# Greedy routing search: the count products hold the threshold comparisons and stream the 64 columns of the choice

## The chip, the cores and the metric

One core of a Trainium2 chip runs the whole program. The metric is the device time of one execution in microseconds; the kernel before is given as the median of three executions. The profile is of one further execution, taken by the hardware profiler.

## What is computed

A gated linear recurrence over 20224 rows of 256 (four sequences of 5056), then a layer of eight experts with a greedy, capacity-bound assignment, then a layer of eight experts with the best expert of each token. The part that matters here is the greedy assignment: all (token, expert) scores are taken in falling order, and a token goes to an expert while that expert has room for 2528 tokens.

```python
def _moe_ref(x, w_gate, w1, w2):
    N, D = x.shape
    E = w_gate.shape[1]
    cap = N // E
    logits = x @ w_gate
    order = np.argsort(-logits.flatten())
    for idx in order:
        tok, e = (int(idx) // E, int(idx) % E)
        if assigned[tok] >= 0 or counts[e] >= cap:
            continue
        assigned[tok] = e
        counts[e] += 1
    for e in range(E):
        mask = assigned == e
        out[mask] = np.maximum(x[mask] @ w1[e], 0.0) @ w2[e]
```

## The kernel before, in words

The program has three stages. `scan_stage` computes the recurrence and the scores. `route_and_experts` finds the greedy assignment and runs the first expert layer. `experts_top1` runs the second.

The assignment is not made token by token. It goes in phases k = 0 to 7, and each closes an expert. In a phase every open token bids for its best open expert, and the kernel looks for the bid level at which the first expert is full. It does so by rounds of a 17-way search: T = 16 thresholds are laid over the interval, and for every threshold and every expert it counts the tokens that choose the expert and bid at least the threshold. Four rounds (`TRIED`) are made in each of the phases 0 to 6, so 28 in all; three more rounds follow in a branch only if an expert would get too many, and in the profiled execution that branch is not taken. Phase 7 needs no search.

The tokens lie as 128 partitions by NG = 160 columns. `column` (L613, bf16, 128 x 20 groups x 8 experts x Q = 8) is 1 where a token chooses an expert. Each round does this:

- VectorE's `above_piece` (L1283) compares the bids with the 16 thresholds into `above` (L614, bf16, 128 x 16 x 160), in two pieces of half the columns (four in phase 0). One piece compares 16 x 80 = 1280 elements of a partition.
- TensorE's `count_piece` (L925) makes 20 matmuls, one for each group of 8 columns, which add up in one PSUM region. The stationary operand is the group's 64 columns of `column`, the moving one its 16 x 8 = 128 columns of `above`, so the sum `cP` (L723) has 64 rows (expert, q) and 128 columns (threshold, q). The second half of the 20 waits for the second piece.
- VectorE's `spread_counts` (L1289) multiplies `cP` with a table `diag` that keeps the entries in which both q agree, adds over q (`part_cnt`), and multiplies with a table `esel` so that each of the 64 partitions holds its count in the place of its expert (`spread`, 64 x 128).
- TensorE's `all_counts` (L934) adds `spread` over its 64 partitions with a matmul against a matrix of ones, so that every partition has all 8 x 16 counts (`allP`). It is in fp32, and the program makes two instructions of it.
- VectorE's `filled` and `next_round` find the highest threshold that fills an expert and set the next 16 thresholds.

Phase 0 runs alone, ahead of the first expert. The phases 1 to 6 run beside the matmuls of the experts 0 to 5, by an order written out by hand: an expert has five blocks of up to 512 tokens with eight slots each, so 40 slots n. In each slot TensorE does `down` of an earlier part (12 matmuls, three groups of four, the third of which reads `m_hl`), then what `beside` (L1054) has for the slot, then `up` (L1025; six matmuls in groups of two). VectorE does `low` (L1477, which makes `m_hl` out of what ScalarE's relu left) and then what its own `beside` (L1519) has. Round r has its pieces of `above` in the slots 6 + 3r and 7 + 3r, its count products in slot 7 + 3r, and spread, `all_counts` in slot 8 + 3r. Below, the rounds of a phase are called A, B, C and D; their count products stand in the slots 7, 10, 13 and 16. Each engine works off its own list in order, so whatever VectorE has queued ahead of a piece of `above` delays it, and a wait of TensorE for that piece delays all matmuls behind it.

`products` (L984) is a later step of each phase that the change doesn't touch. It makes 20 matmuls too, with 128 stationary columns and 40 moving ones, both bf16; it serves for comparison. `mask_by_expert` uses `diag` and `esel` in the branch that is not taken.

Of the kernel before, what the change touches and what calls it, by code (L numbers as in the profile page):

```python
# [21 lines left out]
ALU = mybir.AluOpType  # L22
# [4 lines left out]
BF16 = mybir.dt.bfloat16  # L27
# [3 lines left out]
P = 128  # L31
D = 256
DH = D // P
E = 8
# [12 lines left out]
NG = E * SLOTS // P  # L47
# [9 lines left out]
T = 16  # L57
# [9 lines left out]
Q = 8  # L67
# [30 lines left out]
def pieces(k, r):  # L98

    return 4 if k == 0 and r < TRIED else 2  # L100
# [71 lines left out]
def constants_dve(dve, c, k):  # L172

    st = Steps(dve, k.dve_made)
# [22 lines left out]
    st.do(dve.tensor_scalar(c.esel[:], c.rowf[0:E * Q, 0:E], k.kf[0:E * Q, 1:2], None, ALU.is_equal))  # L197
    st.do(dve.tensor_scalar(c.diag[:], k.rf[0:E * Q, 1, 0:T * Q], k.kf[0:E * Q, 0:1], None, ALU.is_equal))
# [309 lines left out]
def allocate(nc, ctx):  # L508
    c = Consts()
# [13 lines left out]
    c.esel = sb("esel", [E * Q, E])  # L523
# [3 lines left out]
    c.diag = sb("diag", [E * Q, T * Q])  # L527
# [64 lines left out]
def route_and_experts(nc, c, src, w1, w2, w_gate2, w1_next, w2_next, dst):  # L592

    m = "m1_"
# [5 lines left out]
    with ExitStack() as ctx:  # L600
# [6 lines left out]
        bid = sb("bid", [P, NG])  # L607
# [6 lines left out]
        above = sb("above", [P, T, NG], BF16)  # L614
# [25 lines left out]
        part_q = sb("part_q", [E * Q, T, Q])  # L640
        part_cnt = sb("part_cnt", [E * Q, T])
        spread = sb("spread", [E * Q, E, T])
# [80 lines left out]
        cP = bank[0:E * Q, 0:T * Q]  # L723
# [195 lines left out]
        def _(pe):  # L919
            groups = NG // Q  # L920

            def columns(q):
                return column[:, q, :, :].rearrange("p e n -> p (e n)")

            def count_piece(k, r, p):  # L925

                per = groups // pieces(k, r)
                pe.wait_ge(above_ready, above_made(k, r, p))
                for q in range(p * per, (p + 1) * per):
                    mm = pe.matmul(cP, columns(q), above[:, :, q * Q:(q + 1) * Q], start=(q == 0), stop=(q == groups - 1))  # L930
                if p == pieces(k, r) - 1:
                    mm.then_inc(counted, 1)

            def all_counts(k, r):  # L934
                pe.wait_ge(part_ready, k * ROUNDS + r + 1)
                pe.matmul(allP.rearrange("p e t -> p (e t)"), c.ones[0:E * Q, :], spread[:].rearrange("m e t -> m (e t)"),
                          start=True, stop=True).then_inc(summed, 1)
# [296 lines left out]
        def _(dve):  # L1234
# [48 lines left out]
            def above_piece(k, r, p):  # L1283
                w = NG // pieces(k, r)
                here = slice(p * w, (p + 1) * w)
                dve.tensor_tensor(above[:, :, here], bid[:, here].unsqueeze(1).to_broadcast([P, T, w]),
                                  thr[:].unsqueeze(2).to_broadcast([P, T, w]), ALU.is_ge).then_inc(above_ready, 1)

            def spread_counts(k, r):  # L1289
                dve.wait_ge(counted, k * ROUNDS + r + 1)  # L1290
                ph.do(dve.tensor_tensor(part_q[:].rearrange("m t q -> m (t q)"), cP, c.diag[:], ALU.mult))
                ph.do(dve.tensor_reduce(part_cnt[:], part_q[:], AX.X, ALU.add))
                dve.tensor_tensor(spread[:], part_cnt[:].unsqueeze(1).to_broadcast([E * Q, E, T]),
                                  c.esel[:].unsqueeze(2).to_broadcast([E * Q, E, T]), ALU.mult).then_inc(part_ready, 1)
# [27 lines left out]
            def mask_by_expert(n):  # L1322

                dve.wait_ge(mask_counted, n + 1)
                ph.do(dve.tensor_tensor(mask_q[:], qP, c.diag[:, 0:Q], ALU.mult))
                ph.do(dve.tensor_reduce(mask_cnt[:], mask_q[:], AX.X, ALU.add))
                dve.tensor_scalar(mask_row[:], c.esel[:], mask_cnt[:], None,
                                  ALU.mult).then_inc(mask_row_ready, 1)
# [666 lines left out]
```

## Time and profile before

| | us |
|---|---|
| median of 3 executions | 2360.68 (2358.7 to 2362.45) |
| the profiled execution, its own time | 2364.76 |
| its span, first to last instruction | 2363.0 |
| scores and recurrence, about | 0 to 185 |
| phase 0 of the search, up to the first expert | 185 to 265 |
| eight experts of the first layer | 265 to 1352 |
| second layer | 1375 to 2363 |

Over the span the matmuls are busy for 95%, VectorE for 58%, GpSimd for 41%, ScalarE for 35%. In the rows below PE is TensorE's matmul, PEld its weight load, DVE VectorE, ACT ScalarE, POOL GpSimd. A matmul's operands are given as stationary rows*columns and then moving rows x columns, so 128*64 128x128 is a matmul with 64 stationary and 128 moving columns. Matmuls overlap, so the busy time of a group says less than the distance from its start to the start of what follows.

### The profile page before, as it was taken

The numbers are of one execution on the slowest core, as the hardware profiler recorded it, in microseconds if no ns is written. First come the engines' busy times: TensorE is split into PE (matmuls) and PEld (weight loads), VectorE is DVE, ScalarE is ACT, GpSimd is POOL, SyncE is SP. The second block draws the span as 40 slices with busy tenths as digits, with TensorE's granted clock in tenths as the row PEclk, the third lists the DMA queues.
The fourth block names the chain that finished last, engine by engine and source line by source line (L and its number), as shares of the span: only waits on it lengthen the run. The fifth ranks groups of instructions, "written<-read, shape, count | busy, mean of one in ns | idle before, by whom it ended". The sixth has DMA issues, their size and how long they took to land. (4 is left out here: it accounts for less than half of the span.)

```text
span 2363.0 us, 51858 instructions
## 1 busy us (share of the span) xinstructions
PE 2250.3 (95%) x18040; PEld 2120.8 (90%) x18041; DVE 1374.1 (58%) x3360; ACT 822.8 (35%) x2027; POOL 977.7 (41%) x1060
## 2 busy tenths in 40 slices
PE   8983899999999999999999889999999999999999
PEld 7882789888898988889898779999999999999998
DVE  7987777777867787686645443433343333333333
ACT  4540324242332424233333223333333333333333
POOL 6871224333333433333323353545353535335333
PEclk9995799999999999999999989999999999999999
DMA  8984121121212112121221131212121211211111
GB/s 267 328 305 161 49 70 45 38 73 36 75 43 64 50 41 72 37 73 42 80 76 43 46 109 45 72 48 80 42 80 44 80 45 52 71 45 43 41 46 41
DMA packets 86191, 182.95 MB, mean 77 GB/s; under 512 B 14318, under 2 KB 50929, under 8 KB 86066
## 3 DMA queue, kind: packets, MB, share of 16 engines
q0 software_dynamic: 31872, 85.58, 11.7%
q1 hardware_dynamic: 40722, 82.34, 10.5%
q10 hardware_dynamic: 13472, 13.37, 1.6%
q8 instruction: 77, 1.26, 0.2%
q14 instruction: 48, 0.39, 0.1%
HBM read 118.94 MB, written 64.13 MB: 77 GB/s over the span
## 5 line engine op out<-in xcount | busy, mean ns | idle before, releaser
L1931 DVE SCALAR_TENSOR_TENSOR m_hl<-m_hP,m_hh 128x256 fp32r<-128x256 f32 x664 | 281.8, 424 | 519.3 <-ACT m_hh L1891 519.3
L1891 ACT ACTIVATE m_hh<-m_hP 128x256 fp32r<-128x256 f32 x664 | 255.7, 385 | 501.2 <-PE m_hP L1844 500.8
L1170 ACT ACTIVATE m_hh<-m_hP 128x512 fp32r<-128x512 f32 (+1 forms) x320 | 189.9, 594 | 599.6 <-PE m_hP L1032 598.4
L887 POOL DMA_INDIRECT y_rows<-spare,m_dest x164 | 176.9, 1078 | 522.0 <-DVE m_dest L1517 416.2
L1477 DVE SCALAR_TENSOR_TENSOR m_hl<-m_hP,m_hh 128x512 fp32r<-128x512 f32 (+1 forms) x320 | 218.2, 682 | 272.7 <-ACT m_hh L1170 269.1
L877 POOL DMA_INDIRECT spare<-h_rows,m_idx x164 | 196.4, 1198 | 56.7 <-issue 37.5
L1783 POOL DMA_INDIRECT xg<-y_rows,m_idx x168 | 165.7, 987 | 101.5 <-POOL m_idx L1779 70.6
L1794 POOL DMA_INDIRECT out_dram<-m_rows,m_dest x166 | 166.7, 1004 | 50.6 <-issue 50.6
L1779 POOL COPY m_idx<-rows_i 128x2 int32 (+1 forms) x84 | 15.5, 185 | 389.8 <-ACT m_meta L1895 361.1
L1844 PE MATMUL m_hP<-xh,w_0h 128*128 128x256 f32 x656 | 131.8, 282 | 6.5 <-issue 6.5
L1855 PE MATMUL m_yP<-w_1h,m_hh 128*128 128x256 f32 x672 | 137.3, 286 | 0.0
L1844 PE MATMUL m_hP<-xh,w_1h 128*128 128x256 f32 x672 | 134.2, 281 | 2.0 <-issue 2.0
L1855 PE MATMUL m_yP<-w_1h,m_hl 128*128 128x256 f32 x672 | 134.4, 281 | 0.0
L1855 PE MATMUL m_yP<-w_0h,m_hh 128*128 128x256 f32 x656 | 134.2, 286 | 0.0
L1855 PE MATMUL m_yP<-w_1l,m_hh 128*128 128x256 f32 x672 | 133.6, 280 | 0.0
L1844 PE MATMUL m_hP<-xh,w_1l 128*128 128x256 f32 x672 | 133.4, 280 | 0.0
L1844 PE MATMUL m_hP<-xl,w_1h 128*128 128x256 f32 x672 | 133.4, 280 | 0.0
L1855 PE MATMUL m_yP<-w_0h,m_hl 128*128 128x256 f32 x656 | 131.1, 281 | 0.0
L1844 PE MATMUL m_hP<-xh,w_0l 128*128 128x256 f32 x656 | 130.9, 281 | 0.0
L1844 PE MATMUL m_hP<-xl,w_0h 128*128 128x256 f32 x656 | 130.9, 281 | 0.0
L1855 PE MATMUL m_yP<-w_0l,m_hh 128*128 128x256 f32 x656 | 130.4, 280 | 0.0
L438 POOL TENSOR_SCALAR fg<-sig,lbc,lb 128x512 f32<-128x512 f32 (+1 forms) x80 | 117.2, 1473 | 30.5 <-ACT sig L360 27.6
(314 smaller groups left out, 5701.7 us busy)
## 6 DMA issues: line engine op xcount, KB each, us to landing
spare<-in_moe_w_dram SPq DMA_DIRECT2D x32, 1024.0 KB, 6.9
f_in<-in_f_logit_dram SPq DMA_DIRECT2D x39, 512.0 KB, 5.8
x_in<-in_x_dram SPq DMA_DIRECT2D x39, 512.0 KB, 5.1
h_rows<-rows ACTq DMA_DIRECT2D x25, 512.0 KB, 5.8
h_rows<-spare SPq DMA_DIRECT2D x14, 512.0 KB, 6.2
xg<-y_rows,m_idx POOLq DMA_INDIRECT x168
out_dram<-m_rows,m_dest POOLq DMA_INDIRECT x166, 2.4
spare<-h_rows,m_idx POOLq DMA_INDIRECT x164
```

What stands on the lines that cost most here:

```text
L438: pool.tensor_scalar(fg[:, b, d, 0:nt * P], sig[:, d, 0:nt * P], lbc[:, d:d + 1], lb[:, d:d + 1], ALU.mult, ALU.add).then_inc(fg_ready, 1)
L877: pool.indirect_dma_start(xg[:, k, :], None, src[:, :], bass.IndirectOffsetOnAxis(ap=idx[:, k:k + 1].bitcast(U32), axis=0)).then_inc(gathe ...
L887: pool.indirect_dma_start(dst[:, :], bass.IndirectOffsetOnAxis(ap=dest[:, k:k + 1].bitcast(U32), axis=0), rows[(i - 1) % 2][:, k, 0:ROW].b ...
L1170: act.activation(hh[f % 2][:, tokens(i)], hP[f % 2][:, tokens(i)], ACT.Relu).then_inc(hh_ready, 1)
L1477: dve.scalar_tensor_tensor(out=hl[f % 2][:, tokens(i)], in0=hP[f % 2][:, tokens(i)], scalar=0.0, in1=hh[f % 2][:, tokens(i)].bitcast(F32), ...
L1779: pool.tensor_copy(idx[:], c.rows_i[:, bass.ds(i * T2, T2)]).then_inc(idx_ready, 1)
L1783: pool.indirect_dma_start(xg[:, k, :].bitcast(I32), None, src[:, :], bass.IndirectOffsetOnAxis(ap=idx[:, k:k + 1].bitcast(U32), axis=0)).t ...
L1794: pool.indirect_dma_start(dst[:, :], bass.IndirectOffsetOnAxis(ap=dest[:, k:k + 1].bitcast(U32), axis=0), rows[:, k, :], None, bounds_chec ...
L1844: mm = pe.matmul(hP[f % AHEAD], c.w1_s[b][s][:, d, f * P:(f + 1) * P], x[:, d, :], start=(q == 0), stop=(q == len(terms) - 1))
L1855: mm = pe.matmul(yP[k], h[f % AHEAD][:, k * P:(k + 1) * P], c.w2_s[b][s][:, f, 0:D], start=(f == 0 and q == 0), stop=(f == FC - 1 and q == 2))
L1891: act.activation(hh[f % AHEAD][:], hP[f % AHEAD], ACT.Relu).then_inc(hh_ready, 1)
L1931: dve.scalar_tensor_tensor(out=hl[f % AHEAD][:], in0=hP[f % AHEAD], scalar=0.0, in1=hh[f % AHEAD][:].bitcast(F32), op0=ALU.max, op1=ALU.su ...
```

## The change

The two operands of the count products change places. `above` becomes the stationary operand, in a layout that keeps the 128 columns (threshold, q) of a group together; the 64 columns of `column` become the moving one. So `cP` has 128 rows (threshold, q) and 64 columns (expert, q); `part_q` and `part_cnt` have 128 partitions and half as many columns, `spread` has 128 partitions. The table `esel` (by expert) is replaced by `tsel` (by threshold), `diag` gets the new shape, and the matrix of ones in `all_counts` is used with all its 128 rows. VectorE's comparison writes the new layout, in the same pieces of 1280 elements, from patterns with runs of 8. Waits, pieces, slots and the number of instructions stay.

```diff
--- before.py
+++ after.py
@@ -194,8 +194,8 @@
     st.do(dve.tensor_copy(k.rf[:, 1, 0:T * Q], k.rm[:, 1, 0:T * Q]))
     st.do(dve.tensor_scalar(c.dsel[:], c.rowf[:, 0:E], k.kf[:, 0:1], None, ALU.is_equal))
     st.do(dve.tensor_scalar(c.sel[:], k.rf[0:E * Q, 0, :], k.kf[0:E * Q, 1:2], None, ALU.is_equal))
-    st.do(dve.tensor_scalar(c.esel[:], c.rowf[0:E * Q, 0:E], k.kf[0:E * Q, 1:2], None, ALU.is_equal))
-    st.do(dve.tensor_scalar(c.diag[:], k.rf[0:E * Q, 1, 0:T * Q], k.kf[0:E * Q, 0:1], None, ALU.is_equal))
+    st.do(dve.tensor_scalar(c.tsel[:], c.rowf[:, 0:T], k.kf[:, 1:2], None, ALU.is_equal))
+    st.do(dve.tensor_scalar(c.diag[:], k.rf[:, 1, 0:E * Q], k.kf[:, 0:1], None, ALU.is_equal))
     st.do(dve.memset(c.ones_b[:], 1.0))
     for n in range(ROUNDS):
         st.do(dve.memset(c.shrink[:, n:n + 1], float((T + 1.0) ** -(n + 1))))
@@ -520,11 +520,11 @@
     c.part1 = sb("part1", [P, 1])
     c.dsel = sb("dsel", [P, E])
     c.sel = sb("sel", [E * Q, P])
-    c.esel = sb("esel", [E * Q, E])
+    c.tsel = sb("tsel", [P, T])
     c.ones_b = sb("ones_b", [P, P], BF16)
     c.shrink = sb("shrink", [P, ROUNDS])
     c.emin_full = sb("emin_full", [P, E, NG], BF16)
-    c.diag = sb("diag", [E * Q, T * Q])
+    c.diag = sb("diag", [P, E * Q])
 
     c.score_s = sb("score_s", [P, E, TPC + NG])
     c.score = c.score_s[:, :, TPC:TPC + NG]
@@ -611,7 +611,7 @@
         first_s = sb("first_s", [P, NG], BF16)
         top4 = sb("top4", [P, E // 2, NG], BF16)
         column = sb("column", [P, NG // Q, E, Q], BF16)
-        above = sb("above", [P, T, NG], BF16)
+        above = sb("above", [P, NG // Q, T, Q], BF16)
         sure = sb("sure", [P, NG], BF16)
         edge = sb("edge", [P, NG], BF16)
         c_edge = sb("c_edge", [P, E, NG], BF16)
@@ -637,9 +637,9 @@
         pen = sb("pen", [P, E])
         need = sb("need", [P, E])
         thr = sb("thr", [P, T])
-        part_q = sb("part_q", [E * Q, T, Q])
-        part_cnt = sb("part_cnt", [E * Q, T])
-        spread = sb("spread", [E * Q, E, T])
+        part_q = sb("part_q", [P, E, Q])
+        part_cnt = sb("part_cnt", [P, E])
+        spread = sb("spread", [P, E, T])
         fills = sb("fills", [P, E, T])
         nfill_e = sb("nfill_e", [P, E])
         nfill = sb("nfill", [P, ROUNDS])
@@ -720,7 +720,7 @@
         tP = ps("tP", [P, CH])
         first_tP = (tP[:], yP[:, 1, :])
         bank = ps("bank", [P, CH])
-        cP = bank[0:E * Q, 0:T * Q]
+        cP = bank[:, 0:E * Q]
         foundP = bank[:, 0:2 * TILES].rearrange("p (a n) -> p a n", a=2)
         qP = bank[0:E * Q, 0:Q]
         allP = bank[:, 128:128 + E * T].rearrange("p (e t) -> p e t", e=E)
@@ -927,13 +927,13 @@
                 per = groups // pieces(k, r)
                 pe.wait_ge(above_ready, above_made(k, r, p))
                 for q in range(p * per, (p + 1) * per):
-                    mm = pe.matmul(cP, columns(q), above[:, :, q * Q:(q + 1) * Q], start=(q == 0), stop=(q == groups - 1))
+                    mm = pe.matmul(cP, above[:, q, :, :].rearrange("p t n -> p (t n)"), columns(q), start=(q == 0), stop=(q == groups - 1))
                 if p == pieces(k, r) - 1:
                     mm.then_inc(counted, 1)
 
             def all_counts(k, r):
                 pe.wait_ge(part_ready, k * ROUNDS + r + 1)
-                pe.matmul(allP.rearrange("p e t -> p (e t)"), c.ones[0:E * Q, :], spread[:].rearrange("m e t -> m (e t)"),
+                pe.matmul(allP.rearrange("p e t -> p (e t)"), c.ones[:], spread[:].rearrange("m e t -> m (e t)"),
                           start=True, stop=True).then_inc(summed, 1)
 
             def all_ends(q, cols):
@@ -1281,17 +1281,19 @@
                                                op0=ALU.add, op1=ALU.min))
 
             def above_piece(k, r, p):
-                w = NG // pieces(k, r)
+                w = NG // Q // pieces(k, r)
                 here = slice(p * w, (p + 1) * w)
-                dve.tensor_tensor(above[:, :, here], bid[:, here].unsqueeze(1).to_broadcast([P, T, w]),
-                                  thr[:].unsqueeze(2).to_broadcast([P, T, w]), ALU.is_ge).then_inc(above_ready, 1)
+                dve.tensor_tensor(above[:, here, :, :],
+                                  bid[:].rearrange("p (g q) -> p g q", q=Q)[:, here, :].unsqueeze(2).to_broadcast([P, w, T, Q]),
+                                  thr[:].unsqueeze(1).unsqueeze(3).to_broadcast([P, w, T, Q]),
+                                  ALU.is_ge).then_inc(above_ready, 1)
 
             def spread_counts(k, r):
                 dve.wait_ge(counted, k * ROUNDS + r + 1)
-                ph.do(dve.tensor_tensor(part_q[:].rearrange("m t q -> m (t q)"), cP, c.diag[:], ALU.mult))
+                ph.do(dve.tensor_tensor(part_q[:].rearrange("m e q -> m (e q)"), cP, c.diag[:], ALU.mult))
                 ph.do(dve.tensor_reduce(part_cnt[:], part_q[:], AX.X, ALU.add))
-                dve.tensor_tensor(spread[:], part_cnt[:].unsqueeze(1).to_broadcast([E * Q, E, T]),
-                                  c.esel[:].unsqueeze(2).to_broadcast([E * Q, E, T]), ALU.mult).then_inc(part_ready, 1)
+                dve.tensor_tensor(spread[:], part_cnt[:].unsqueeze(2).to_broadcast([P, E, T]),
+                                  c.tsel[:].unsqueeze(1).to_broadcast([P, E, T]), ALU.mult).then_inc(part_ready, 1)
 
             def filled(k, r):
                 dve.wait_ge(summed, k * ROUNDS + r + 1)
@@ -1322,9 +1324,9 @@
             def mask_by_expert(n):
 
                 dve.wait_ge(mask_counted, n + 1)
-                ph.do(dve.tensor_tensor(mask_q[:], qP, c.diag[:, 0:Q], ALU.mult))
+                ph.do(dve.tensor_tensor(mask_q[:], qP, c.diag[0:E * Q, 0:Q], ALU.mult))
                 ph.do(dve.tensor_reduce(mask_cnt[:], mask_q[:], AX.X, ALU.add))
-                dve.tensor_scalar(mask_row[:], c.esel[:], mask_cnt[:], None,
+                dve.tensor_scalar(mask_row[:], c.tsel[0:E * Q, 0:E], mask_cnt[:], None,
                                   ALU.mult).then_inc(mask_row_ready, 1)
 
             def accept(k):
```

## Rows read from the trace of the kernel before

**Rows 1.** Busy time by stretch: us, then each engine's busy us (instructions), clock, DMA, GB/s.

```profile
185.00:262.00 77.00, 34.71 (x305) 27.24 (x306) 60.82 (x152) 12.70 (x23) 13.68 (x30) 0.51 0.41 134
...
405.00:545.00 140.00, 139.38 (x1078) 124.51 (x1077) 102.97 (x266) 46.87 (x99) 48.56 (x46) 1.00 0.17 54
```

**Rows 2.** Waits of TensorE, 262 to 1352 us: us in total, times, longest.

```profile
PE m_hP L1032 <- DVE m_hl L1477: 3.8, 6, 0.7
```

**Rows 3.** Lines 930 (counts), 989 (products): duration ns min/median/max, first and last start, forms.

```profile
L930 PEld LDWEIGHTS m_bank<-m_above,m_column x560: 106/110/178, 197.2 to 1020.4; 128*64 128x64 bf16 x187
L930 PE MATMUL m_bank<-m_above,m_column x560: 219/219/317, 197.2 to 1020.4; 128*64 128x128 bf16 x187
...
L989 PEld LDWEIGHTS m_bank<-m_hit_row,spare x1280: 96/97/118, 237.9 to 1156.7; 128*128 128x128 bf16 x183
L989 PE MATMUL m_bank<-m_hit_row,spare x1280: 179/181/216, 237.9 to 1156.8; 128*128 128x40 bf16 x183
```

**Rows 4.** Timeline, round A of phase 2: start, us, engine, line, operation, names, shape, count.

```profile
428.10 1.54 DVE L1286 TENSOR_TENSOR m_above<-m_bid,m_thr 128x1280 bf16<-128x1280 f32 x1
...
428.94 0.67 PE L1044 MATMUL m_yP<-w_1h,m_hl 128*128 128x264 f32 x4
...
429.54 1.30 PE L930 MATMUL m_bank<-m_above,m_column 128*64 128x128 bf16 x20
...
431.35 0.63 PE L1032 MATMUL m_hP<-xh,w_1l 128*128 128x512 f32 x2
```

**Rows 5.** Timeline, TensorE, a slot with nothing between down and up.

```profile
310.23 0.65 PE L1044 MATMUL m_yP<-w_0h,m_hl 128*128 128x264 f32 x4
...
311.18 0.40 PE L1032 MATMUL m_hP<-xh,w_0l 128*128 128x512 f32 x1
```

**Rows 6.** Timeline, TensorE, a slot with the 20 products.

```profile
354.58 0.64 PE L1044 MATMUL m_yP<-w_0h,m_hl 128*128 128x264 f32 x4
355.06 0.68 PE L989 MATMUL m_bank<-m_hit_row,spare 128*128 128x40 bf16 x20
...
356.13 0.63 PE L1032 MATMUL m_hP<-xh,w_0l 128*128 128x512 f32 x2
```

**Rows 7.** Timeline, TensorE, a slot with all_counts.

```profile
434.65 0.64 PE L1044 MATMUL m_yP<-w_1h,m_hl 128*128 128x264 f32 x4
435.24 0.49 PE L936 MATMUL m_bank<-m_spread,ones 64*128 64x128 f32 x2
...
436.22 0.63 PE L1032 MATMUL m_hP<-xh,w_1l 128*128 128x512 f32 x2
```

**Rows 8.** Timeline, TensorE in the first stage: fp32 matmuls with 128 stationary columns.

```profile
100.52 2.02 PE L334 MATMUL rP<-ident_wg,h 128*128 128x136 f32 x16
```

**Rows 9.** Timeline, round B: the second piece of above, the count products.

```profile
440.45 1.48 DVE L1286 TENSOR_TENSOR m_above<-m_bid,m_thr 128x1280 bf16<-128x1280 f32 x1
...
441.54 1.30 PE L930 MATMUL m_bank<-m_above,m_column 128*64 128x128 bf16 x20
```

**Rows 10.** Timeline, the same in rounds C and D.

```profile
450.95 1.49 DVE L1286 TENSOR_TENSOR m_above<-m_bid,m_thr 128x1280 bf16<-128x1280 f32 x1
...
452.76 1.30 PE L930 MATMUL m_bank<-m_above,m_column 128*64 128x128 bf16 x20
...
462.87 1.48 DVE L1286 TENSOR_TENSOR m_above<-m_bid,m_thr 128x1280 bf16<-128x1280 f32 x1
...
463.80 1.35 PE L930 MATMUL m_bank<-m_above,m_column 128*64 128x128 bf16 x20
```

**Rows 11.** Timeline, phase 0, second round: the last piece's products, then VectorE.

```profile
208.73 0.50 PEld L930 LDWEIGHTS m_bank<-m_above,m_column 128*64 128x64 bf16 x5 [0.23 <-DVE m_above L1286]
209.51 0.28 DVE L1291 TENSOR_TENSOR m_part_q<-m_bank,diag 64x128 f32<-64x128 f32 x1 [0.83 <-PE m_bank L930]
```

**Rows 12.** Timeline, VectorE ahead of phase 0: flat patterns, then runs of 8.

```profile
189.85 0.80 DVE L1257 TENSOR_TENSOR m_ranked_s<-m_is_best_s,emin_full 128x1280 bf16<-128x1280 bf16 x1
...
191.85 0.82 DVE L1263 TENSOR_TENSOR m_column<-m_ranked_s,m_first_s 128x1280 bf16<-128x1280 bf16 x1
```

## The prediction

> **What bounds the kernel now.** I read the busy time by stretch first. In one expert of the first layer TensorE is busy for 139.38 of 140 us, VectorE for 102.97; ahead of the first expert, in phase 0, TensorE has 34.71 of 77 us and VectorE 60.82, at a granted clock of 0.51, that is mostly at 1.2 GHz [rows 1]. Then the waits: over all eight experts TensorE waited for VectorE's `m_hl` 6 times, 3.8 us in total [rows 2], once in each of the six experts with a search (it falls into the branch behind the fourth round). So in phases 1 to 6 each microsecond of TensorE's own work counts as long as VectorE's data comes in time, and in phase 0 the chain runs through VectorE, with TensorE as a link. The second layer isn't touched.
>
> Then the timeline, for what the steps of the search cost TensorE there. Busy times mislead here, so I take the distance from the start of the last four matmuls of `down` to the start of the second pair of `up`. With nothing between it is 311.18 - 310.23 = 0.95 us [rows 5]. With the count products it is 431.35 - 428.94 = 2.41 [rows 4], so they cost 1.46 us. With the 20 `products` it is 356.13 - 354.58 = 1.55 [rows 6], a cost of 0.60. With the two instructions of `all_counts` it is 436.22 - 434.65 = 1.57 [rows 7], a cost of 0.62.
>
> Two things make 1.46 out of 20 matmuls. One is the pitch: 20 in 1.30 us of which the last takes 0.219 is 57 ns each for 128 columns [rows 3, 4]; `products` have 26 ns for 40 columns, (0.68 - 0.18)/19 [rows 3, 6]. The other is the edges. The first count starts 0.60 us behind the start of the last group of `down` (429.54 - 428.94), the first product 0.48 behind (355.06 - 354.58); what is left over beyond 20 pitches is 1.46 - 1.14 = 0.32 for the counts and 0.60 - 0.52 = 0.08 for the products. The counts load 64 columns, `all_counts` 64 rows, where their neighbours load 128 by 128. `all_counts` shows the same: fp32 matmuls with 128 by 128 stationary and 136 moving columns take at most 2.02/16 = 0.126 us each, and some 0.116 if the last one alone is given 0.28 [rows 8], so two should cost about 0.23, not 0.62. I read from this that going into the 64-wide form and out of it costs TensorE 0.24 us around the counts and 0.39 around `all_counts`. After the change both are 128 by 128.
>
> **The change, part by part.**
>
> *Count products in phases 1 to 6.* Stationary 128 columns, moving 64. The nearest row is `products`: 0.60 us for 20 matmuls with 128 stationary bf16 columns. The 24 further columns add between nothing (26 ns may be a floor that doesn't depend on columns) and, on a line from 40 to 128 columns, 24 x 31/88 = 8.5 ns each, 0.17 us for 20. Half of 57 is 28, so I take 2.5 ns, 0.05 us: 0.65 us instead of 1.46, a gain of 0.81 (0.69 to 0.86).
>
> *`all_counts` in phases 1 to 6.* 0.23 instead of 0.62, a gain of 0.39. Bounds: nothing, if what I call edges belongs to the fp32 matmul itself, to 0.39.
>
> *What of it lasts, round by round.* The gain is lost where VectorE's second piece of `above` comes too late, since half of the products wait for it. About 0.09 us of the edge lies ahead of the first product, so that starts sooner by this; ten products then take 0.28; a piece is seen 0.05 us after its end.
> - A: products from 429.45, second half wanted at 429.73; the piece ends at 428.10 + 1.54 = 429.64 [rows 4]. No wait: 0.81. Behind it `all_counts`: 0.39.
> - B: VectorE works without a pause from the `low` behind A's products to this piece, so the piece comes only as much sooner as VectorE's own steps get shorter, 0.12 us (below): 441.93 - 0.12 + 0.05 = 441.86. TensorE, ahead by the 0.39 of `all_counts` and the edge, begins at 441.54 - 0.48 = 441.06 and wants it at 441.34 [rows 9]. It waits 0.52, and of 0.81 there is 0.29 left. Behind it 0.39.
> - C: VectorE has waited for TensorE between, so the reckoning starts anew. Piece at 452.44 + 0.05; products from 452.76 - 0.48 = 452.28, second half wanted at 452.56 [rows 10]. No wait: 0.81 and 0.39.
> - D: piece at 464.35 + 0.05; products from 463.71, second half wanted at 463.99: a wait of 0.41, against 0.05 before (this round's products already take 1.35 and not 1.30 us) [rows 10]. 0.45 left, and 0.39.
>
> Sum of a phase: 0.81 + 0.29 + 0.81 + 0.45 + 4 x 0.39 = 3.92 us. I take the other five phases to be like this one. Six phases: 23.5 us.
>
> *Phase 0.* Here VectorE waits 0.83 us for the last five products, at 1.2 GHz: from 208.73 to 209.47, so 0.74 [rows 11]. With half the columns four pitches of 0.107 become 0.053 and the last product is a little shorter: 0.27 us. The first round has other VectorE work in that place, so three rounds: 0.8 us. TensorE stands still before each of these steps, so no edges are gained.
>
> *VectorE's own steps.* The multiply with `diag` reads 64 columns and not 128, at 128 partitions and not 64. It takes 0.28 us now [rows 11]; half as wide it is between 0.14 and 0.28. I take 0.06 us for it and as much for the reduction behind it, 0.12 a round; the last multiply keeps its 128 columns. In phase 0 four times, 0.5 us; elsewhere it is hidden, but for the 0.12 that I used in B. Phase 0 gives 1.3 us; as the first expert begins at the low clock, where the same work takes about twice as long, part of it goes if the clock rises at the same moment as before: 1.1 (0.6 to 3, if the rise moves).
>
> *The comparison itself.* Same 1280 elements, fp32 in, bf16 out, now in runs of 8. The nearest row with runs of 8 on both sides is `column`, 0.82 us, against 0.80 for the same count of elements in flat patterns [rows 12]. So I take no change. It is bf16, though, and no row shows fp32 in such a pattern: between 0 and 0.1 us more a piece. 0.1 would cost 0.2 in B and less in the other rounds, with D's one piece, some 0.5 us a phase and 4 us in all with phase 0.
>
> *The tables.* Two constants at the start, one with 8 columns more, one with 64 fewer: below 0.1 us. The branch is not taken.
>
> Sum: 23.5 + 1.1 = 24.6 us. The profiled execution took 2364.76 us (span 2363.0), so it would take 2340.2; it lies 4.1 us above the median 2360.68, and the gain is the same there: 2336.1.
>
> **The rivals.**
>
> *Only the columns count.* If the edges are not a matter of the 64-wide form, `all_counts` stays and a round gains 20 x 29 ns = 0.58. Then A and C keep 0.58, B meets its piece almost in time (0.54) and D keeps 0.25: 1.95 us a phase, 11.7 in six, 12.8 with phase 0: 2348. For it: no row shows a 64-wide matmul among 64-wide ones. Against it: two kinds of 64-wide steps, one by rows and one by columns, both cost too much in the same place, and `products` don't.
>
> *VectorE gives nothing back.* If the pieces that end late in B and D wait less than I reckon (VectorE's chain moves with TensorE more than I see), all 24 rounds gain 1.20: 28.8 + 1.1 = 29.9, 2331.
>
> *The weight load becomes the bound* (slower). Twice the columns are loaded per matmul. If a load of 128 bf16 columns is paced as an fp32 one, 0.116 us [rows 8], 20 products cost 2.32 + 0.08 = 2.40 instead of 1.46: 24 x 0.94 = 22.6 us lost, 24 x 0.39 = 9.4 and 1.1 won, 12 us slower: 2373. It decides from a pitch of 90 ns on. Against it: the loads of 128 bf16 columns in `products` take 97 ns and follow each other at 26, those of 64 columns 110 [rows 3]. For it: `products` read every second element, the change reads neighbours; no row has just this load.
> The Trainium skill has a rule for this in "TensorE: Matmul & The Clock Gate", section "LDWEIGHTS (loading the stationary operand)": a load takes its columns divided by 1.2 ns, which is 53 ns for 64 and 107 for 128. By that rule a round would lose some 0.8 us on its products, and the kernel would take about 2370. The trace doesn't agree: 128 columns at a pitch of 26 ns.
>
> *No change.* The count products get shorter and TensorE waits for `above` by as much in every round. For it: B and D. Against it: A and C have their pieces in time, and TensorE, not VectorE, is full. 2359.
>
> **How the numbers follow.** Chances: forecast 0.66 (2333 to 2341), only the columns 0.14, VectorE gives nothing back 0.10, no change 0.05, weight load or a dearer comparison 0.05. The range reaches over the first three with the bounds of the pitch, of the comparison and of the clock's rise: 2329 to 2350. Within 0.2% (4.7 us, about what a measurement of this kernel can tell from no change): 0.05; slower 0.05; faster 0.90.
>
> **What would show it.** `products`-like pitch: line 930 with 128*128 128x64 and 20 in about 0.75 us. Distance from the last `down` group to the second `up` pair 1.60 with the counts in A and C, 1.9 to 2.1 in B and D with TensorE waiting for `m_above` inside the group; 1.18 with `all_counts`, and its shape 128*128. Pieces of `above` at 1.48 us. An expert with a search shorter by 3.9 us, phase 0 by 1.3. If `above` takes over 1.6 us, or the distance with `all_counts` stays at 1.57, the sum is wrong at that term.

## The result

The changed kernel took 2337.97 us (median of four executions, 2329.19 to 2344.65); the kernel before, beside it on the same chip, took 2361.41 (2358.7 to 2362.45). The ratio on record is 0.9888 (the two medians alone give 0.9901), with a 95% interval of 0.9862 to 0.9914: some 20 to 33 us faster. The forecast was 2336.1, with a range of 2329 to 2350.

The profiled execution of after is the slowest of its four, 2344.65 us. First the page: the span, then busy time, share and instructions of each engine.

```profile
span 2342.9 us, 51858 instructions
...
PE 2218.2 (95%) x18040; PEld 2099.0 (90%) x18041; DVE 1372.3 (59%) x3360; ACT 821.1 (35%) x2027; POOL 975.6 (42%) x1060
```

TensorE is busy for the same 95% as before: the span shrank with its work. By stretch, phase 0 and then about one expert with a search (us, busy us and instructions of each engine, clock, DMA share, GB/s), as [rows 1]:

```profile
185.00:262.00 77.00, 26.87 (x312) 20.55 (x312) 60.35 (x152) 14.03 (x26) 14.16 (x32) 0.58 0.40 139
...
403.00:538.00 135.00, 133.75 (x1070) 120.51 (x1069) 102.40 (x267) 46.04 (x96) 48.85 (x46) 1.00 0.17 55
```

An expert with a search takes 135 us and not 139, and in it TensorE is no longer full: 1.25 of 135 us are idle, against 0.62 of 140 in [rows 1]. The waits of TensorE from 255 to 1340 us (us in total, times, longest) say for what:

```profile
PE m_bank L930 <- DVE m_above L1286: 3.8, 12, 0.3
PE m_hP L1032 <- DVE m_hl L1479: 3.2, 5, 0.7
```

Line 930 is new against [rows 2]: twelve waits, two in each of six phases. The instructions (duration in ns as min/median/max, first and last start, forms), as [rows 3]:

```profile
L930 PEld LDWEIGHTS m_bank<-m_column,m_above x560: 95/98/132, 200.6 to 1002.2; 128*128 128x128 bf16 x187
L930 PE MATMUL m_bank<-m_column,m_above x560: 193/193/242, 200.6 to 1002.2; 128*128 128x64 bf16 x187
...
L936 PE MATMUL m_bank<-m_spread,ones x56: 270/275/582, 205.1 to 1005.3; 128*128 128x128 f32 x56
...
L1286 DVE TENSOR_TENSOR m_above<-m_bid,m_thr x64: 818/1482/1497, 199.8 to 1000.4; 128x1280 bf16<-128x1280 f32 x48, 128x640 bf16<-128x640 f32 x16
```

A load of 128 columns takes 98 ns, less than one of 64 took (110), and a piece of `above` in runs of 8 takes 1.482 us, as flat ones did. Round A of phase 2, counts and then sum, on the timeline (start, us, engine, line, operation, names, shape, count), as [rows 4, 7]:

```profile
428.31 0.64 PE L1044 MATMUL m_yP<-w_1h,m_hl 128*128 128x264 f32 x4
...
428.80 0.76 PE L930 MATMUL m_bank<-m_column,m_above 128*128 128x64 bf16 x20
...
429.94 0.63 PE L1032 MATMUL m_hP<-xh,w_1l 128*128 128x512 f32 x2
...
433.24 0.64 PE L1044 MATMUL m_yP<-w_1h,m_hl 128*128 128x264 f32 x4
433.73 0.49 PE L936 MATMUL m_bank<-m_spread,ones 128*128 128x128 f32 x2
...
434.52 0.63 PE L1032 MATMUL m_hP<-xh,w_1l 128*128 128x512 f32 x2
```

The distance from the last group of `down` to the second pair of `up` is 429.94 - 428.31 = 1.63 with the counts (2.41 before) and 434.52 - 433.24 = 1.28 with `all_counts` (1.57 before). In round B the products stand in two groups, with a wait between (in brackets: idle time before the second group, and what ended it), as [rows 9]:

```profile
438.94 1.48 DVE L1286 TENSOR_TENSOR m_above<-m_bid,m_thr 128x1280 bf16<-128x1280 f32 x1
...
439.28 0.65 PE L1044 MATMUL m_yP<-w_1h,m_hl 128*128 128x264 f32 x4
...
439.77 0.47 PE L930 MATMUL m_bank<-m_column,m_above 128*128 128x64 bf16 x10
...
440.48 0.46 PE L930 MATMUL m_bank<-m_column,m_above 128*128 128x64 bf16 x10 [0.24 <-DVE m_above L1286]
...
441.32 0.62 PE L1032 MATMUL m_hP<-xh,w_1l 128*128 128x512 f32 x2
```

The piece ends at 440.42 and the second ten start at 440.48, 0.71 behind the first ten, where ten products alone take 0.29: the distance is 2.04. Round D looks alike (459.78 to 461.89, 2.11).

Where the 20.1 us between the two spans (2363.0 and 2342.9) lie:

| stretch | before | after | difference |
|---|---|---|---|
| start to the first comparison of phase 0 | 196.33 | 199.75 | +3.42 |
| phase 0: first comparison to the order | 36.06 | 34.72 | -1.34 |
| order to the first `up` | 32.91 | 32.72 | -0.19 |
| six experts with a search | 834.17 | 813.57 | -20.60 |
| two experts without, gap, second layer | 1263.55 | 1262.17 | -1.38 |

I don't count the first row as the change's. Its code differs only in two small constants between before and after, and over the nine profiles of this study it lay between 186.4 and 199.8 us, in no order that follows the edits (196.9 and 194.4 in two further kernels that hold the change). This alone spreads whole executions by some 13 us, while the mean phase of the changed kernel differed by 0.1 us between its two profiles. The last row isn't explained either: the five profiles that hold the change have 1261.9 to 1262.2 us there, the four that don't 1263.1 to 1264.9, with code that the change doesn't touch. Of the 1.4 us between before and after, 0.7 lie at two places of the second layer where TensorE waits for gathered rows `xg`. Why they differ is not shown. So the experiments are read by two lengths: a **phase**, the mean of experts 1 to 5 (first `up` to first `up`; 138.82 before, 135.19 after), and **phase 0** (36.06 and 34.72). What sets the first stage's length from one execution to the next stays open.

### The profile page after: what moved, and what is told of

The parts are those of the page before. It is cut to its first block and busy times, and to the rows that moved or that the text cites. A ratio compares the mean times of both kernels' runs of the same rounds, so it can differ in the third digit from the quotient of the medians.

```text
span 2342.9 us, 51858 instructions
## 1 busy us (share of the span) xinstructions
PE 2218.2 (95%) x18040; PEld 2099.0 (90%) x18041; DVE 1372.3 (59%) x3360; ACT 821.1 (35%) x2027; POOL 975.6 (42%) x1060
## 5 line engine op out<-in xcount | busy, mean ns | idle before, releaser
L887 POOL DMA_INDIRECT y_rows<-spare,m_dest x164 | 182.0, 1110 | 504.9 <-DVE m_dest L1519 400.3
L877 POOL DMA_INDIRECT spare<-h_rows,m_idx x164 | 184.0, 1122 | 54.8 <-issue 37.5
```

Source lines behind the costliest of these rows:

```text
L877: pool.indirect_dma_start(xg[:, k, :], None, src[:, :], bass.IndirectOffsetOnAxis(ap=idx[:, k:k + 1].bitcast(U32), axis=0)).then_inc(gathe ...
L887: pool.indirect_dma_start(dst[:, :], bass.IndirectOffsetOnAxis(ap=dest[:, k:k + 1].bitcast(U32), axis=0), rows[(i - 1) % 2][:, k, 0:ROW].b ...
```

## The experiments

The theory: the gain has two sources. One is the pitch of the count products (from the start of one to the start of the next), which goes with the moving columns (128 to 64). The other is that no step of the search is 64 wide any more, neither in stationary columns nor in rows, so TensorE loses nothing on the way in and out. VectorE's pieces take part of it back in B and D. The rivals: only the columns count; or the load of the stationary columns sets the pitch.

Phase and phase 0 in us, with the change of the phase against before or after, and the whole-execution ratio, each to the kernel before run beside it, with its interval:

| kernel | phase | against | phase 0 | median | ratio |
|---|---|---|---|---|---|
| e1_sum128 | 137.64 | before -1.18 | 36.02 | 2357.58 | 0.9969 [0.9952, 0.9987] |
| e2_count128 | 137.78 | before -1.04 | 36.02 | 2362.68 | 0.9989 [0.9973, 1.0006] |
| e5_both128 | 136.68 | before -2.14 | 35.94 | 2352.51 | 0.9958 [0.9943, 0.9973] |
| e4_same | 135.29 | before -3.53 | 34.71 | 2340.21 | 0.9903 [0.9883, 0.9923] |
| e3_duties | 134.17 | after -1.02 | 34.71 | 2325.76 | 0.9848 [0.9823, 0.9874] |
| e6_vector_pad | 137.38 | after +2.19 | 34.72 | 2347.25 | 0.9934 [0.9908, 0.996] |
| e7_uneven | 135.83 | after +0.64 | 34.72 | 2344.76 | 0.991 [0.9877, 0.9943] |

And the distances, `down` to the second pair of `up` around the counts and around `all_counts`, as means over the six phases. (In round C `all_counts` stands in slot 14, where the program has another `down` and not `up` behind it; there the distance goes to that one's second group of four.)

| kernel | counts A, B, C, D | sum A, B, C, D | pitch, ns |
|---|---|---|---|
| before | 2.40, 2.39, 2.38, 2.43 | 1.61, 1.55, 1.59, 1.55 | 56 |
| after | 1.62, 2.11, 1.63, 2.11 | 1.29, 1.18, 1.23, 1.18 | 29 |
| e1_sum128 | 2.40, 2.45, 2.38, 2.47 | 1.40, 1.18, 1.20, 1.17 | 56 |
| e2_count128 | 2.14, 2.14, 2.13, 2.26 | 1.69, 1.57, 1.58, 1.55 | 56 |
| e5_both128 | 2.14, 2.32, 2.13, 2.34 | 1.43, 1.17, 1.19, 1.17 | 56 |
| e3_duties | 1.63, 1.63, 1.63, 1.61 | 1.17, 1.17, 1.23, 1.18 | 29 |
| e6_vector_pad | 2.18, 2.60, 1.83, 2.38 | 1.32, 1.18, 1.23, 1.18 | 29 |
| e7_uneven | 1.62, 1.74, 1.63, 1.61 | 1.32, 1.17, 1.23, 1.18 | 29 |

**The sum over 128 rows.** The kernel before, and only `all_counts` is widened, by 64 rows of zeros:

```diff
-        spread = sb("spread", [E * Q, E, T])
+        spread = sb("spread", [P, E, T])
...
+                st.do(pool.memset(spread[E * Q:P], 0.0))
...
-                pe.matmul(allP..., c.ones[0:E * Q, :], spread...
+                pe.matmul(allP..., c.ones[:], spread...
...
-                dve.tensor_tensor(spread[:], part_cnt...
+                dve.tensor_tensor(spread[0:E * Q], part_cnt...
```

> The kernel before, with one thing altered: the sum over partitions (all_counts) runs over all 128 rows, the upper 64 of spread being zero. Operands of the count products as before. Theory (a step 64 rows or columns wide costs TensorE at its edges): the distance from the last group of down to the second pair of up falls from about 1.57 to about 1.2 us in all four rounds; in round B the count products then stand 0.2 us waiting for the second piece; some 1.2 us less per searched phase, 7 us in all, about 2354. Rival (only the number of columns counts): the distance stays at 1.57, time as before, 2361.

The moving columns and the count of instructions are the same, the contraction is twice as long, and the step is cheaper (timeline of TensorE, round A of phase 2):

```profile
433.06 0.64 PE L1045 MATMUL m_yP<-w_1h,m_hl 128*128 128x264 f32 x4
433.66 0.49 PE L937 MATMUL m_bank<-m_spread,ones 128*128 128x128 f32 x2
...
434.45 0.63 PE L1033 MATMUL m_hP<-xh,w_1l 128*128 128x512 f32 x2
```

The distance is 1.39 here, where TensorE also waits a little for `spread`, and 1.17 to 1.20 in the other rounds, against 1.55 to 1.59. The phase gains 1.18 us. So half of the matmul's rows were not half of its price: working with 64 rows between neighbours of 128 by 128 costs some 0.37 to 0.39 us. By the starts in round B, 0.09 of it stands ahead of the first of the two instructions, 0.10 between the two (0.213 to 0.109) and 0.17 behind the second. The part between the two shows in their durations too, 373 ns against 275 after the change:

```profile
L936 PE MATMUL m_bank<-m_spread,ones x56: 272/373/579, 201.8 to 1023.8; 64*128 64x128 f32 x56
```

**The counts with 128 stationary columns, operands not exchanged.** The next group's columns are loaded too, and the 64 rows that they make in PSUM are not read:

```diff
-        column = sb("column", [P, NG // Q, E, Q], BF16)
+        column = sb("column", [P, NG // Q + 1, E, Q], BF16)
...
-        cP = bank[0:E * Q, 0:T * Q]
+        cP = bank[:, 0:T * Q]
...
-                return column[:, q, :, :].rearrange("p e n -> p (e n)")
+                return column[:, q:q + 2, :, :].rearrange("p g e n -> p (g e n)")
```

> The kernel before, with the stationary operand of the count products widened from 64 to 128 columns (the next group's columns, whose sums are not read); the 128 moving columns stay. Theory: the edges go (first product 0.12 instead of 0.21 us behind the last matmul of down, up follows without a gap), but the pitch stays at 56 ns as it belongs to the moving columns: distance 2.15 to 2.2 instead of 2.40 in A, B and C, a little more in D, which waits for its piece; some 0.9 us a phase, 5 us in all, about 2356. Rival 1 (only the columns): nothing changes, 2361. Rival 2 (the pitch of 56 ns was the load of 64 columns, which is not of the fast kind): the pitch falls to about 26 to 30 ns, distance 1.6 in A and C as in the changed kernel, about 2350. Rival 3 (loading 128 columns costs more): pitch above 56 ns, slower than 2361.

Line 931 there (duration in ns), and round A on the timeline:

```profile
L931 PEld LDWEIGHTS m_bank<-m_above,m_column x560: 95/98/152, 192.7 to 1009.5; 128*128 128x128 bf16 x187
...
422.92 0.65 PE L1045 MATMUL m_yP<-w_1h,m_hl 128*128 128x264 f32 x4
423.41 1.29 PE L931 MATMUL m_bank<-m_above,m_column 128*128 128x128 bf16 x20
...
425.05 0.62 PE L1033 MATMUL m_hP<-xh,w_1l 128*128 128x512 f32 x2
```

The 20 products still take 1.29 us, a pitch of 56 ns: twice the stationary columns leave it alone, so it belongs to the moving ones. But the first product starts 423.41 - 422.92 = 0.49 behind the last group's start, not 0.60 [rows 4], and the distance is 2.13, not 2.41. By the means of round A, 2.14 against 2.40, the entry and the exit cost 0.26 us: 0.11 ahead of the first product, 0.12 between the last one and `up` (0.15 to 0.03), the rest within the first pair of `up`. The phase gains 1.04 us. By whole executions the gain isn't told from nothing (0.9973 to 1.0006); six phases of 1.04 are 6.2 us, 0.26%, which lies just inside that interval. The phases carry the verdict.

**Both widenings together**, the two diffs above, operands not exchanged:

> Both widenings in the kernel before: 128 stationary columns in the count products and 128 rows in the sum over partitions, the operands not exchanged. Theory: what is left between this and the changed kernel is the pitch, 56 against 29 ns, less what B and D lose to waiting: about 2.0 us a phase less than before, 12 us in all, about 2349, and the changed kernel some 10 us below it. Rival (only the columns): as before, 2361.

-2.14, where the single ones add up to -2.22. The rest of the change's -3.63, 1.49 us, comes with the exchange, that is with the pitch of 29 in the place of 56. In round B the distance is 2.32, above A's 2.14, and the 20 products take 1.47 and not 1.29 us.

```profile
435.01 0.65 PE L1046 MATMUL m_yP<-w_1h,m_hl 128*128 128x264 f32 x4
435.50 1.47 PE L932 MATMUL m_bank<-m_above,m_column 128*128 128x128 bf16 x20
...
437.32 0.63 PE L1034 MATMUL m_hP<-xh,w_1l 128*128 128x512 f32 x2
```

I read this as TensorE, which arrives earlier, waiting for the second piece, already without the exchange.

**The changed kernel once more**, unaltered, beside these three:

> The changed kernel once more, unaltered, to have its time beside the others and a second profile. Searched phases of 135.2 us on the mean, phase 0 (first comparison to the first order) 34.7 us, in this profile too; what differs between the two profiles then lies in the first stage and in the gathers. About 2338.

Phase 135.29 and phase 0 34.71, as in the first profile (135.19, 34.72), while its first stage took 189.31 and not 199.75: the span is 2333.2 us, not 2342.9. This is what places the spread in the first stage.

**Pieces of `above` earlier on VectorE.** If the waits in B and D are all that is left to win, then putting VectorE's later work behind the pieces must bring it. In blocks 1 and 2 of an expert the search step goes ahead of the block's own duties (`lessen`, `best_expert`, `count_tiles`), of which two move one slot later in block 1:

```diff
                         low(i, f)
+                        late = j in (1, 2) and f < 3
+                        if late:
+                            beside(o, FC * j + f)
                         if f == 0:
                             lessen(i)
-                        elif f == 1:
+                        elif f == (2 if j == 1 else 1):
                             best_expert(i)
                             count_tiles(i)
...
-                        beside(o, FC * j + f)
+                        if not late:
+                            beside(o, FC * j + f)
```

> The changed kernel with VectorE's list reordered in the second and third block of an expert: lessen comes behind the search's step of its slot, best_expert and count_tiles behind it too, in the second block one slot later. Nothing is taken out. Theory (B and D wait because VectorE has 1.2 us and 0.6 us of other work queued ahead of the second piece): the distance with the count products falls from 2.1 us to 1.6 in B and D, A and C stay at 1.6; 0.95 us a phase, 5.7 us in all, about 2333. Rival 1 (the wait goes elsewhere: m_hl comes late, or the branch behind round D): B and D are at 1.6, but the searched phases stay at 135.2 us. Rival 2 (the wait is not VectorE's queue): B and D stay at 2.1.

Round B there, timeline of VectorE and TensorE:

```profile
422.63 1.49 DVE L1286 TENSOR_TENSOR m_above<-m_bid,m_thr 128x1280 bf16<-128x1280 f32 x1
424.02 0.19 DVE L1490 TENSOR_TENSOR m_is_best<-m_s,m_top 128x32 f32<-128x32 f32 x1
424.11 0.65 PE L1044 MATMUL m_yP<-w_1h,m_hl 128*128 128x264 f32 x4
...
424.60 0.76 PE L930 MATMUL m_bank<-m_column,m_above 128*128 128x64 bf16 x20
...
425.74 0.63 PE L1032 MATMUL m_hP<-xh,w_1l 128*128 128x512 f32 x2
```

The piece ends at 424.12, ahead of the products, and `m_is_best`, which stood ahead of it, comes behind. The distance is 1.63 as in A, and 1.61 to 1.63 in all four rounds. The phase gains 1.02 us against after; the waits for `m_above` within the experts are gone, and what is left was there (`m_hl` 6 times, 3.9 us; in after's profile 5 times, 3.2 us, and 0.6 us once in the same place with no cause named). The six experts take 806.7 us and not 813.6. At 2325.76 us this is the fastest kernel of the study; some 7 us of its lead over after are the experts'. In its profile what lies beyond that stands in the first stage (186.38 us), which the edit doesn't touch; the executions behind the median have no profile of their own, so for them this is likely and not shown.

**More work for VectorE ahead of each piece.** The changed kernel with one more addition over 160 fp32 columns, some 0.36 us, ahead of each piece in the phases 1 to 6; its result isn't used:

```diff
             def above_piece(k, r, p):
+                if k > 0:
+                    ph.do(dve.tensor_tensor(slot[:], bid[:], dead[:], ALU.add))
```

> The changed kernel with one more VectorE instruction ahead of each piece of above in phases 1 to 6 (bids plus a table, 160 columns in fp32, into a tile that is not read before it is written again): 0.33 us and a semaphore each, 0.36. It measures what a dearer comparison would have cost. By my reckoning D has one such instruction between its last wait for TensorE and the piece that counts, so 0.36; B two, 0.72; A and C have next to no room any more, some 0.6 each: 2 us a phase or a little more, 13 us in all, about 2351. Rival (VectorE has room in these slots, as its busy share of 76% says): under 0.5 us a phase, 2340.

The phase grew by 2.19 us, and the wait (us in total, times, longest; 255 to 1340 us) went from 12 times and 3.8 us to

```profile
PE m_bank L930 <- DVE m_above L1288: 9.9, 17, 0.7
```

All four count distances are longer, A 2.18 and C 1.83 among them; together they make 1.5 us of the 2.19, and most of the rest stands where TensorE waits for the ranks `m_run` (0.35) and for the `m_hl` ahead of B's products (0.16), which also come later. So A and C, which the prediction's reckoning has in time by less than 0.1 us, had little slack indeed, and a comparison that took longer would have been paid for in nearly all rounds. VectorE's time ahead of the pieces is the new limit.

**Uneven pieces.** The other way to have the second piece early: 16 groups in the first and 4 in the second, so that only four products wait for the late one.

```diff
+def piece_groups(k, r, p):
+    n = NG // Q
+    if pieces(k, r) == 4:
+        return p * n // 4, (p + 1) * n // 4
+    return (0, 16) if p == 0 else (16, n)
...
```

> The changed kernel with pieces of 16 and 4 groups instead of 10 and 10 in phases 1 to 6, so that the second piece of above takes 0.7 us instead of 1.48 and the first 2.3. D: the low between the pieces waits for TensorE, so the second piece ends some 0.7 us sooner and the wait of 0.5 goes. B: VectorE works without a pause, so the second piece ends when it did, and the low between comes 0.8 us later, later than down needs its m_hl: the wait moves there, 0.5 us. Sum: 0.4 us a phase better, 2.5 us in all, about 2336. Rival (the low has room): B's wait shrinks too as 16 groups run before it, 0.7 us a phase.

This missed. The distances did shorten (B 1.74, D 1.61), but the phase became 0.64 us longer. The waits in the same stretch:

```profile
PE m_tP L1029 <- DVE m_run L1520: 4.4, 6, 0.7
PE m_hP L1039 <- DVE m_hl L1486: 3.9, 6, 0.7
...
PE m_yP L1051 <- DVE m_hl L1486: 2.6, 6, 0.4
```

The first piece takes 2.29 us now, and the engine works in order: the `m_hl` behind it comes late for `down` once a phase, 0.43 us (2.6 in six), and in another place the ranks `m_run` come 0.73 us late. By these idle times 1.17 us a phase are lost and about 0.87 won on the four count distances, +0.30 of the +0.64 that was measured. But a wait costs more than the engine's idle time, since the matmul behind it no longer overlaps the one ahead. The two places in the second expert, first in after (for the first of them the line of 439.28 in round B above goes with it), then in e7:

```profile
438.80 0.65 PE L1044 MATMUL m_yP<-w_1l,m_hh 128*128 128x264 f32 x4
...
447.91 0.62 PE L1032 MATMUL m_hP<-xl,w_1h 128*128 128x512 f32 x2
448.40 0.63 PE L1022 MATMUL m_tP<-ident,spare 128*128 128x128 f32 x4
```

```profile
436.79 0.64 PE L1051 MATMUL m_yP<-w_1l,m_hh 128*128 128x264 f32 x4
437.87 0.75 PE L1051 MATMUL m_yP<-w_1h,m_hl 128*128 128x264 f32 x4 [0.43 <-DVE m_hl L1486]
...
446.12 0.62 PE L1039 MATMUL m_hP<-xl,w_1h 128*128 128x512 f32 x2
447.48 0.63 PE L1029 MATMUL m_tP<-ident,spare 128*128 128x128 f32 x4 [0.74 <-DVE m_run L1520]
```

From start to start the two places take 1.08 and 1.36 us and not 0.48 and 0.49, so they cost 0.60 and 0.87 here, 0.59 and 0.85 as means over the experts 1 to 5. That is 1.44 lost and 0.87 won, +0.57. Nearly all that is left is an idle stretch of some 0.4 us in a single expert, behind round D, for which the profile names no cause. After's profile doesn't have it; that of e4, the same kernel, does.

## Why the prediction was right

The forecast case came, and nearly by its own terms.

- **The edges**, read from two steps that cost more than their matmuls, were right in size: 0.24 us supposed around the counts and 0.26 shown by e2, 0.39 around `all_counts` and 0.37 shown by e1. The rival "only the columns count" falls with these two runs, and with after's sum distances of 1.18 in B and D.
- **The pitch**: 28.5 ns taken, 29 shown; the counts cost 1.62 - 0.95 = 0.67 and not 0.65. The rival with the weight load as the bound is out by after's pitch and, apart from it, by e2. The chosen row, `products` [rows 3], was a fair stand-in though it reads every second element. The rule of the Trainium skill in "TensorE: Matmul & The Clock Gate", section "LDWEIGHTS (loading the stationary operand)", which gives 107 ns for 128 columns, doesn't hold as a pace here: loads of 98 ns, near that figure, follow each other every 29 ns, and the measurement decides.
- **The waits in B and D**: B gained 0.28 where 0.29 was worked out; so close is luck, since the gain without the wait is 0.76 and not 0.81, the wait 0.48 and not 0.52, and in the changed kernel's second profile B gained 0.33. D gained 0.32 and not 0.45: its wait is 0.50 us and not 0.41, by D's distance with and without it (2.11 and e3's 1.61). Of a phase's terms this one was mis-sized most. The 0.1 stands in `lessen`, VectorE's three steps ahead of D's piece, whose length the prediction left as it was. Before, from the first of them to the piece [rows 10], 462.87 - 462.30 = 0.57; after, 459.51 - 458.84 = 0.67, alike in all six phases:

```profile
462.30 0.18 DVE L1483 COPY m_s<-spare 128x32 f32<-128x32 f32 x1
```

```profile
458.84 0.22 DVE L1485 COPY m_s<-spare 128x32 f32<-128x32 f32 x1
...
459.51 1.48 DVE L1286 TENSOR_TENSOR m_above<-m_bid,m_thr 128x1280 bf16<-128x1280 f32 x1
```

  Why the same steps take longer there stays open. e3 shows that the wait is what it was said to be, since both rounds fall to 1.63 and 1.61 when the piece comes in time. "VectorE gives nothing back" is out, and so is "no change".
- **The sum in A and C** gained 0.32 and 0.36 instead of 0.39. In A TensorE is sooner and VectorE isn't, so `spread` comes a little late; in e3, where it comes in time, the distance is 1.17. In C what follows is another `down`, 0.97 us away where nothing stands between; `all_counts` still costs 0.25 there and not 0.23.
- **A phase**: 0.78 + 0.28 + 0.75 + 0.32 + 0.32 + 0.37 + 0.36 + 0.37 = 3.55 from the distances, 3.63 by its length, 3.92 forecast.
- **Six phases** gave 20.6 and not 6 x 3.63 = 21.8, since the first expert gained 2.45 only (140.08 to 137.63). The cause shows in the granted clock. Before, in the first expert, which starts at 265.31:

```profile
265.00:270.00 5.00, 4.70 (x15) 3.85 (x16) 1.22 (x5) 0.67 (x2) 3.15 (x4) 0.63 0.30 88
```

and after, where it starts at 267.19:

```profile
265.00:270.00 5.00, 3.51 (x11) 2.56 (x10) 1.38 (x2) 1.05 (x2) 3.05 (x4) 0.50 0.17 52
270.00:275.00 5.00, 5.00 (x24) 4.25 (x23) 4.00 (x11) 1.20 (x2) 0.94 (x1) 0.72 0.18 52
```

  A mean of 0.63 in the first slice puts the rise from 1.2 to 2.4 GHz at about 268.7, 0.72 in the second at 272.8: 3.4 and 5.6 us behind the start. The 2.2 us more at half the clock cost about 1.1 us. That the rise might move was named as an open end of phase 0's term, and with it that term comes to some 0.2 to 0.4 us, below the 0.6 that the prediction gave as its least. The change needn't be what moves it: in e1, whose phase 0 is as long as before, the rise comes about 5.7 us behind the first expert's start too (mean clock 0.56 from 265 to 270 us, a start at 263.66), and that expert takes 140.13 us against 137.64 for the next five.
- **Phase 0** gave 1.34 for 1.3. Its two parts show apart in the same place as [rows 11]:

```profile
211.97 0.29 PEld L930 LDWEIGHTS m_bank<-m_column,m_above 128*128 128x128 bf16 x5 [0.45 <-DVE m_above L1286]
...
212.45 0.23 DVE L1293 TENSOR_TENSOR m_part_q<-m_bank,diag 128x64 f32<-128x64 f32 x1 [0.54 <-PE m_bank L930]
212.71 0.22 DVE L1294 TENSOR_REDUCE m_part_cnt<-m_part_q 128x8 f32<-128x64 f32 x1
```

  In the rounds behind the first VectorE's idle time is 0.54 and not 0.83, and the two steps take 0.23 and 0.22 and not 0.28 each. The runs e1, e2 and e5, which keep the moving columns, leave phase 0 at 36.0: neither widening does anything where TensorE stands still ahead of the step.
- **The comparison** in runs of 8 costs no more: 1.482 against 1.484 us.

By terms the profiles give 20.6 + 1.3 = 21.9 us against 24.6. The measured medians, 23.4 apart (23.5 for e4, beside 28 executions of before), agree more closely than that. But a single execution's first stage varies by several microseconds, and 1.4 us of the difference of the profiles stand behind the last search, in a part for which the prediction had no term. So this closeness is partly luck.

## What to carry to other kernels

A small matmul step between large ones is to be priced by the distance between its neighbours, with and without it, not by its own duration: here the two instructions of `all_counts` cost 0.62, and widened to the neighbours' shape, with zeros, 0.23. Where an operand pair is unequal, try the wider one as the stationary operand and move the narrower: here the pitch fell from 56 to 29 ns. When TensorE gets faster in a shared schedule, the next limit is the engine that feeds it in order; what that engine has queued ahead of the feeding instruction is then worth reordering, and cutting its work into longer pieces may only move the wait.

## What the runs showed of the hardware

Before the result I had only inferred that the 64-wide forms cost something by themselves. They do, in both directions: 64 stationary columns about 0.26 us (2.40 to 2.14 in A, nothing but the columns changed), for entering and leaving, and 64 rows of two fp32 instructions about 0.37 us (1.55 in round B before, 1.18 in e1's), for entering, leaving and the step from the first to the second, with neighbours of 128 by 128. The Trainium skill, "TensorEngine Tiling (Array Packing)", section "Key Properties", says that a change of tiling mode drains TensorE, without a price. The trace agrees as far as the first count of the 64-wide form started 0.60 us behind the start of the last group of `down` and that of the 128-wide form 0.49; that these plain matmuls count as such modes is my reading and is not shown by itself.

The pitch of bf16 products at the full clock was 26 ns for 40 moving columns, 29 for 64 and 56 for 128, with 128 stationary columns each time; with 64 stationary ones it was 56 for 128 too.
